# Phi, its ReLU and the value products moved within a head pair, and the routing logits computed through four column groups of TensorE

**Trace summary.** One profiled execution on the slowest core, in us unless ns is written; L12 is line 12 of the kernel. 1 busy time (PEld: TensorE's weight loads), 2 busy tenths in 40 slices (PEclk: granted clock), 3 DMA queues, 4 the chain that ended last, 5 costly groups with the idle time before them and its releaser, 6 DMA issues.

```text
span 1005.2 us, 16736 instructions
## 1 busy us (share of the span) xinstructions
PE 978.6 (97%) x5424; PEld 811.9 (81%) x5425; DVE 650.6 (65%) x1254; ACT 501.5 (50%) x1050; POOL 465.1 (46%) x333
## 2 busy tenths in 40 slices
PE   7999999899989999999999999999999999999998
PEld 4667767576768888888888878999999999999997
DVE  4787676877866544444444448777777777777664
ACT  5877677677531412002220156565565565655653
POOL 4665585667684985205735157232332322322222
PEclk8999999999999999999999999999999999999999
DMA  9554464462674935215571210010010110100000
GB/s 215 139 146 131 119 198 129 138 210 82 229 256 150 360 126 169 84 42 197 206 307 42 73 54 0 2 64 0 2 63 1 32 32 1 63 1 1 32 1 32
DMA packets 51015, 103.73 MB, mean 103 GB/s; under 512 B 7424, under 2 KB 16640, under 8 KB 50432
## 3 DMA queue, kind: packets, MB, share of 16 engines
q1 hardware_dynamic: 35216, 58.06, 19.7%
q10 hardware_dynamic: 12816, 35.33, 9.7%
q0 software_dynamic: 2912, 9.44, 2.8%
HBM read 82.62 MB, written 20.19 MB: 102 GB/s over the span
## 4 chain that ended last, share of the span: by engine, by line
PE 83%; DVE 9%; DMA 2%; issue 2%; POOL 1%; ACT 1%; SPq 1%; DVEq 0%; ACTq 0%; POOLq 0%
PE scores L1655 6%; PE scores L1657 6%; PE scores L1656 6%; PE average L1563 4%; PE average L1565 4%; PE average L1564 4%; PE scores L1554 4%; PE scores L1553 4%; PE average L1444 4%; PE scores L1552 4%; PE average L1672 2%; PE mix L1673 2%; PE turned L1672 2%; PE average L1673 2%; PE turned L1673 2%
## 5 line engine op out<-in xcount | busy, mean ns | idle before, releaser
L643 POOL TENSOR_TENSOR g_lo<-g,g_hi 128x384 fp32r<-128x384 f32 x96 | 98.0, 1020 | 274.9 <-ACT g_hi L865 274.3
L606 POOL TENSOR_TENSOR ring<-ring 128x2048 fp32r<-128x2048 f32 x28 | 128.2, 4628 | 94.0 <-ACT ring L794 77.5
L794 ACT ACTIVATE ring<-ring 128x2048 fp32r<-128x2048 f32 x28 | 52.2, 1908 | 175.9 <-PE average L1565 75.7
L1655 PE MATMUL scores<-yt_hi,w_in_hi 128*128 128x384 f32 x384 | 131.1, 341 | 1.7 <-DVE yt_lo L1298 1.7
L1657 PE MATMUL scores<-yt_hi,w_in_lo 128*128 128x384 f32 x384 | 129.5, 337 | 0.0
L855 ACT ACTIVATE sq<-scores 128x384 f32<-128x384 f32 x96 | 47.2, 491 | 164.2 <-PE scores L1657 164.2
L1656 PE MATMUL scores<-yt_lo,w_in_hi 128*128 128x384 f32 x384 | 128.8, 335 | 0.0
L1290 DVE COPY_PREDICATED ser<-big,th 128x384 f32<-128x384 int32 x96 | 119.2, 1241 | 3.3
L1285 DVE TENSOR_TENSOR ser<-ser,sq 128x384 f32<-128x384 f32 x96 | 55.9, 582 | 95.9 <-ACT ser L858 95.9
L669 ACT ACTIVATE prob<-scores,nmx 128x128 f32<-128x128 f32 (+3 forms) x128 | 66.4, 526 | 46.3 <-DVE nmx L945 46.0
L1552 PE MATMUL scores<-ring,xt_hi 128*128 x200 | 80.8, 404 | 1.4 <-DVE xt_lo L1137 0.8
(11 more groups left out here) (291 smaller groups left out, 2494.5 us busy)
## 6 DMA issues: line engine op xcount, KB each, us to landing
ring<-in_w ACTq DMA_DIRECT2D x12, 2048.0 KB, 9.5
q_sb<-in_qt SPq DMA_DIRECT2D x46, 288.0 KB, 4.1
k_sb<-in_kt SPq DMA_DIRECT2D x32, 288.0 KB, 4.2
xin<-x_sorted SPq DMA_DIRECT2D x27, 256.0 KB, 2.7
y_sorted<-y_sb SPq DMA_DIRECT2D x25, 256.0 KB, 2.3
v_sb<-in_v SPq DMA_DIRECT2D x16, 256.0 KB, 2.7
ring<-in_w SPq DMA_DIRECT2D x8, 512.0 KB, 5.0
ring<-in_w SPq DMA_DIRECT2D x2, 2048.0 KB, 10.0
```

Of the source, the lines that this page charges most:

```text
L606: pool.tensor_tensor(ring[:, ring_at(k), 1, part], ring[:, ring_at(k), 1, part].bitcast(F32), ring[:, ring_at(k), 0, part].bitcast(F32), A ...
L643: pool.tensor_tensor(g_lo[:, t % GRING, :], g32[:, t % 2, :], g_hi[:, t % GRING, :].bitcast(F32), ALU.subtract).then_inc(g_lo_ok, 1)
L1655: mm(ff_h(t), w_h, yt_hi[:, j % 2, c, :], start=c == 0, stop=False)
```

**Old kernel.**

- time, median of 3 runs (lowest to highest): 1007.68 us (1006.66 to 1008.74)
- the profiled execution: its time, its span: 1007.01 us, 1005.2 us
- TensorE matmul busy: 978.6 us (97%)
- VectorE busy: 650.6 us (65%)
- ScalarE busy: 501.5 us (50%)
- GpSimd busy: 465.1 us (46%)
- in the 200 us from 60 to 260 us (attention): granted clock: 0.96 to 1.00 in each 40 us

**Reference program.**

```python
# attention: B=4, H=8, S=576, D=64
scores = where(causal, -1e9, (1/sqrt(D)) * q @ k.T)
a = exp(scores - scores.max(-1)); a /= a.sum(-1) + 1e-9
local = a @ v
phi = lambda x: where(x > 0, x, exp(x) - 1.0) + 1.0
mem_out = (phi(q) @ M_prev) / (phi(q) @ z_prev + 1e-6)
g = 1 / (1 + exp(-beta))
x = g * mem_out + (1 - g) * local          # then [2304 tokens, 512]
# mixture: 8 experts, 512 -> 1024 -> 512
logits = x @ w_gate; e_idx = argmax(logits, axis=1)
gate_w = softmax(logits)[e_idx]; eom = sigmoid(x @ w_output_gate)
out[t] = gate_w * eom[t, e] * (relu(x[t] @ w1[e]) @ w2[e])
# dense: 512 -> 2048 -> 512
h = x @ w_in; y = (h - tanh(h)) @ w_out
```

**Modification.**

- `phis` (VectorE) is done at step 0 of its pair (step 1 for the first) and no longer at step 3; its ReLU is done by ScalarE right behind the exponential, and no longer by GpSimd. GpSimd's `k_rest(n)` now waits for the phi of the pair before.
- `weights_l` (VectorE) is done at step 2 of the next pair and no longer at step 4 of its own; its first operation is in two halves.
- `average(n - 1, [0])` is no longer at the end of step 0 but joined to `[1]` in step 1.
- In `score` both masks of a step follow both heads' products for steps 2 and 3.
- In `back` the last tile has all 128 rows (the rest are zeros).
- The logits: `part` takes the weights, padded to 32 columns, as the stationary operand of four products, one per chunk of 128 of the model dimension, each in a column group of its own; ScalarE copies the partial sums out (`move_part`), and `logit` sums the four groups and turns them back in one product with a 0/1 matrix. `part` runs at step 1, `logit` at step 2 of the routed pairs. In the last batch `logit` runs one tile behind `part`.

```diff
             def k_rest(n):
                 pool.wait_ge(rounded, n * 2 + 1)
+                pool.wait_ge(phi_ok, n)
...
-            def relu_q(n):
-
-                pool.wait_ge(q_exp, n + 1)
-                pool.tensor_scalar(q_sb[:, n % 2, :], q_sb[:, n % 2, :], 0.0, None, ALU.max).then_inc(q_relu, 1)
...
                 act.activation(qexp[:, :], q_sb[:, n % 2, :], ACT.Exp).then_inc(q_exp, 1)
+                act.wait_ge(q_exp, n + 1)
+                act.activation(q_sb[:, n % 2, :], q_sb[:, n % 2, :], ACT.Relu).then_inc(q_relu, 1)
...
+            def move_part(b, half, bank):
+
+                act.wait_ge(part_done, 2 * b + half)
+                w = sum(rows(i) for i in ROUTE[half])
+                if b or half == 2:
+                    act.wait_ge(logit_ok, 2 * b + half - 1)
+                act.activation(part_sb[:, 2 * P:2 * P + w], bank[:, 0:w], ACT.Copy).then_inc(part_ok, 1)
...
                     m = n * QT + i
+                    if 0 <= b < B - 1 and half in ROUTE and i == 1:
+                        move_part(b, half, s_ps[m % 2][1])
                     if m + 1 < NP * QT:
                         exps(m + 1)
...
+            dve.tensor_reduce(chosen[:, :], ident[:, :].rearrange("p (c e) -> p e c", e=GROUP)[:, 0:2 * E, :], AX.X, ALU.add)
...
-                dve.scalar_tensor_tensor(wts[:, p, :, 0:2], sums[:, p, :, :], 1e-9, inv_l[:, n % PAIRS, :, :], ALU.add, ALU.mult
-                                         ).then_inc(wts_l, 1)
+                for h in range(2):
+                    each = dve.tensor_scalar(wts[:, p, :, h], sums[:, p, :, h], 1e-9, inv_l[:, n % PAIRS, h:h + 1], ALU.add, ALU.mult)
+                each.then_inc(wts_l, 1)
...
-                    if n < NP and i == (3 if n < NP - 1 else 4):
+                    if n < NP and i == (1 if n == 0 else 0):
                         phis(n)
+                    if i == 2 and 1 <= n < NP:
+                        weights_l(n - 1)
...
-                    if i == 4 and n < NP:
+                    if i == 4 and n == NP - 1:
                         weights_l(n)
...
-                        if i >= 2:
+                    if i >= 2:
+                        for h in range(2):
                             last = mm(s_ps[p][h][:, i * P:W], identb[:, :], maskb[:, :], start=False, stop=True)
...
-            def logit(i, buf, bank, a):
+            def part(i, bank):
 
                 R = rows(i)
                 for c in range(CD):
-                    last = mm(bank[0:R, a:a + 2 * E], xlt[:, buf, c, 0:R], wgo_sb[:, c, :], start=c == 0, stop=c == CD - 1)
+                    last = mm(bank[c * GROUP:(c + 1) * GROUP, 0:R], wgo_sb[:, c, :], xlt[:, i % 4, c, 0:R], start=True, stop=True,
+                              tile_position=(0, c * GROUP))
                 return last
 
-            def logits_of(b, half):
+            def logit(b, i, bank, a):
+
+                return mm(bank[:, a:a + 2 * E], part_of(b, i), chosen[:, :], start=True, stop=True)
+
+            def parts_of(b, half, bank):
 
                 if b == 0 and half == 1:
                     pe.wait_ge(c_dma, 16)
+                pe.wait_ge(xl_act, b * QT + (2 if half == 1 else QT))
+                for r, i in enumerate(ROUTE[half]):
+                    last = part(i, bank[:, r * P:(r + 1) * P])
+                last.then_inc(part_done, 1)
+
+            def logits_of(b, half):
+
+                if b == 0 and half == 1:
                     pe.wait_ge(l_clear, 1)
-                pe.wait_ge(xl_act, b * QT + (2 if half == 1 else QT))
+                pe.wait_ge(part_ok, 2 * b + half)
                 for i in ROUTE[half]:
-                    last = logit(i, i % 4, m_ps, LOGITS + i * 2 * E)
+                    last = logit(b, i, m_ps, LOGITS + i * 2 * E)
                 last.then_inc(logit_ok, 1)
...
-                    if routed and half in ROUTE and i in (1, 2):
-                        pe.wait_ge(xl_act, b * QT + (0 if half == 1 else 3) + i)
+                    if routed and half in ROUTE and i == 1:
+                        pe.wait_ge(xl_act, b * QT + (1 if half == 1 else 4))
+                    if routed and half in ROUTE and i == 2:
+                        pe.wait_ge(part_ok, 2 * b + half)
                     if m + 1 < NP * QT:
                         score(m + 1)
+                    if routed and half in ROUTE and i == 1:
+                        parts_of(b, half, s_ps[m % 2][1])
...
                     if 1 <= n <= NP:
-                        if i == 1:
+                        if i == 1 and n < NP:
+                            average(n - 1, [0, 1])
+                            average_first(n - 1)
...
                     if 1 <= n <= NP:
-                        if i == 0:
-                            average(n - 1, [0])
                         if i == 3:
                             back(n - 1, 1)
...
-                logit(i, i % 4, t_ps[1], i * 2 * E).then_inc(logit_ok, 1)
+                part(i, last_part(i)).then_inc(part_done, 1)
+                if i:
+                    pe.wait_ge(part_ok, 2 * (B - 1) + i)
+                    logit(B - 1, i - 1, t_ps[1], (i - 1) * 2 * E)
+            pe.wait_ge(part_ok, 2 * (B - 1) + QT)
+            logit(B - 1, QT - 1, t_ps[1], (QT - 1) * 2 * E).then_inc(logit_ok, 1)
```

More of the change, by code:

```diff
@@ L53 @@
 G2_LAG = 4
+GROUP = 32
 TURNS = {7: 0, 9: 1, 11: 2, 13: 3}
@@ L98, in build @@
         gates = sb("gates", [P, 2, H], F32)
-        inv_l = sb("inv_l", [P, PAIRS, QT, 2], F32)
+        inv_l = sb("inv_l", [P, PAIRS, 2], F32)
         inv_g = sb("inv_g", [P, PAIRS, 2], F32)
         shift = sb("shift", [P, 2], F32)
-        wgo_sb = sb("wgo_sb", [P, CD, 2 * E], F32)
+        wgo_sb = sb("wgo_sb", [P, CD, GROUP], F32)
+        chosen = sb("chosen", [P, 2 * E], F32)
         table = sb("table", [P, 4, TABLE], I32)
@@ L157, in build @@
         mz_sb = sb("mz_sb", [P, 2, 2, D + 1], F32)
-        phi = sb("phi", [P, 2, S], F32)
+        phi = sb("phi", [P, 2, QT * P], F32)
         prob = sb("prob", [P, 2, 1024], F32)
@@ L162, in build @@
         wts = sb("wts", [P, 2, QT, 4], F32)
-        ot_sb = sb("ot_sb", [P, S], F32)
+        ot_sb = sb("ot_sb", [P, QT * P], F32)
         mixed = sb("mixed", [P, 2, 4, D], F32)
@@ L201, in build @@
         qexp = sb("qexp", [P, S], F32)
-        assert place[0] <= 229368
+        spare = place[0]
         place[0] = end_weights
@@ L213, in build, with part_of @@
         assert place[0] <= 229368
+        place[0] -= QT * P * 4
+        part_sb = sb("part_sb", [P, QT * P], F32)
+        assert place[0] - 3 * P * 4 >= spare
+        def part_of(b, i):
+            at = i * P if b == B - 1 else (i - ROUTE[1 if i < ROUTE[2][0] else 2][0] + 2) * P
+            return part_sb[:, at:at + P]
         place[0] = place_of(RING - 1)
@@ L273, in build @@
         r_order, r_slots = sem("r_order"), sem("r_slots")
+        part_done, part_ok = sem("part_done"), sem("part_ok")
         scattered, filled, first_filled = sem("scattered"), sem("filled"), sem("first_filled")
@@ L300, in build, with last_part @@
         VM = 4 * 16
+        def last_part(i):
+            return [s_ps[0][0], s_ps[0][1], s_ps[1][0]][i % 3][:, 0:P]
         last_banks = [s_ps[1][1], o_ps[1], o_ps[0], s_ps[1][1], o_ps[1]]
@@ L362, in _ @@
             load_v(1)
-            sp.dma_start(wgo_sb[:, :, :], wgo.rearrange("(c p) e -> p c e", p=P)).then_inc(c_dma, 16)
+            sp.dma_start(wgo_sb[:, :, 0:2 * E], wgo.rearrange("(c p) e -> p c e", p=P)).then_inc(c_dma, 16)
             def next_k2(n):
@@ L500, in _ @@
             pool.memset(q_st[:, :, 0, S:S + D].bitcast(F32), 0.0)
+            pool.memset(wgo_sb[:, :, :], 0.0)
             pool.memset(mz_sb[:, :, :, :], 0.0).then_inc(c_pool2, 1)
@@ L565, in _ @@
             for n in range(NP + 2):
-                if n < NP:
-                    relu_q(n)
                 if n >= 2:
@@ L735, in move_x @@
                 if b:
-                    act.wait_ge(logit_ok, 2 * b - 1 + (i == QT - 1))
+                    act.wait_ge(part_done, 2 * b - 1 + (i == QT - 1))
                 elif i == QT - 1:
-                    act.wait_ge(logit_ok, 1)
+                    act.wait_ge(part_done, 1)
                 act.activation(xlt[:, i % 4, :, 0:R], bank[:, :].rearrange("p (c r) -> p c r", c=CD)[:, :, 0:R], ACT.Copy).then_inc(xl_act, 1)
+            def move_part(b, half, bank):
[4 more added lines that the diff above has]
+                act.activation(part_sb[:, 2 * P:2 * P + w], bank[:, 0:w], ACT.Copy).then_inc(part_ok, 1)
             for half in range(2):
@@ L783, in _ @@
             route_exps(0, B - 1)
[L784 to L789, removed]
+            act.wait_ge(phi_ok, NP)
+            for i in range(QT + 1):
+                if i < QT:
+                    act.wait_ge(x_flip, (B - 1) * QT + i + 1)
+                    act.wait_ge(part_done, 2 * (B - 1) + (1 if i == QT - 1 else 0))
+                    R = rows(i)
```

(54 more changed lines are left out.)

**Estimate beforehand.** It took nearly full TensorE and short turns through VectorE, with phi on the chain, to bound the attention stage; 5.5 + 3.5 + 0.5 - 1.5 = 8 us, from 1007.7 to 999.7 us, range 993.5 to 1005.

**Outcome.** Change in run time: +0.2%.

The changed kernel took 1009.03 us (median of 20 runs, 1007.04 to 1013.07) against 1007.47 us (20 runs, 1005.78 to 1009.42): 1.002 times the time before, 95% interval 1.0012 to 1.0029. It is slower by 0.2%.

A forecast was written before the change was run, and what follows sets the result against it.

The forecast's parts named there:

- the moved weights: Local-part weights on VectorE: leaving step 0 frees a place for phi, so little should come back; no cost given for their new place.
- The phi part: Attention stage, VectorE: phi leaving step 3, with the later first value product, was expected to give back 5.5 us.
- the 6.6 us of waits at the scalings: Attention stage: TensorE's waits for VectorE's scaling, 4.6 and 2.0 us, taken as the most phi and the join give back.
- ScalarE's new work: ScalarE's added ReLU, 678 ns per pair, and one copy per half batch: 1.5 us of new waits allowed.
- The logits: TensorE logits in three batches: 0.2 us saved a tile, 3.5 us over 15 tiles; about 0.5 us more in the last batch.
- The narrow products in four column groups: Logits on TensorE: the eight narrow instructions a tile overlap in column groups and take an estimated 0.4 us.
- The last batch: Logits following one another on TensorE: gains about 0.5 us in spite of one more copy.

**Why the prediction was wrong.**

The forecast was 999.7 us, 8 us faster; measured were 1009.03 us, 1.6 us slower. The main cause is that the change puts a tiny VectorE operation, the sums of the exponentials times the gate (10 elements a partition), to a place where in most pairs of heads GpSimd's 2.66 us subtraction of Q's low part is running. VectorE's operation is held until that instruction ends. With this operation alone put back at its old place the change took 994.9 us and was faster than the kernel before by 1.1% (ratio 0.9888, 0.9871 to 0.9905). With it alone moved to the new place, the kernel before rose from 1008.0 to 1019.8 us.

**The step that failed: the moved weights have no term in the sum.** The prediction used their leaving only for phi ("at step 0 phi takes the place that the weights of the local part leave free, so little should come back there") and put their new place at nothing, without a reason. Phi's own move went well (its part alone gave 11.3 us); the new place of the weights cost 14.1 us. In VectorE's order it lies between the copy and the row maxima (`nmx`) shown here, and the trace of the kernel before already had GpSimd's subtraction there. Timeline before, 75 to 79.3 us, VectorE and GpSimd (start us, us):

```profile
76.11 0.56 DVE L957 COPY pt<-turned 128x384 f32<-128x384 f32 x1 [0.53 <-PE turned L1417]
76.61 2.64 POOL L529 TENSOR_TENSOR q_st<-q_sb,q_st 64x1152 fp32r<-64x1152 f32 x1 [0.97 <-ACT q_sb L715]
77.54 0.76 DVE L942 TENSOR_REDUCE nmx<-scores 128x1 f32<-128x576 f32 x1 [0.87 <-PE scores L1360]
...
78.40 0.17 DVE L983 RECIPROCAL wts<-wts 128x2 f32<-128x2 f32 x1
```

In the nine pairs that route no tokens and have the operation at its new place, the two small operations took 2.3 to 3.1 us, where the one operation before took 0.2 to 0.4 us. The row maxima, the scaling and TensorE behind them came late. TensorE's waits for the scaling rose from 8.2 to 11.7 us in the attention stage (the prediction counted two of their four rows before, 6.6 us), and a wait of 3.3 us came in the last batch, where the operation is held beside GpSimd's splitting of expert weights. With the operation back at its old place 3.0 us are left of these 15.0 us. VectorE's extra 21 us of busy time are nearly all this holding: 24.3 us from 60 to 260 us for the two halves, 4.1 us for the one operation before.

**What shows that it is the running GpSimd instruction.** The form of the operation was not the main cause: as one scalar_tensor_tensor it was held for 2.51 us and ended 0.03 us behind the subtraction, and the kernel took 1005.5 us. With the subtraction cut into four instructions of 0.77 us, the two halves ended with the second of them, after 1.43 us, and the kernel took 1001.8 us. The Trainium skill's page SBUF — State Buffer, section "Who interferes with whom", states it as a rule: VectorE and GpSimd share a port pair as an exclusive lock for a whole instruction, wanted by VectorE's tensor_scalar in a two-port mode and by its operations with two SBUF inputs against a GpSimd instruction that reads SBUF. The traces agree for both forms, and for the row maxima from PSUM, which took 0.76 us beside a running subtraction and 0.70 to 0.76 us elsewhere. They go beyond the rule in one point: beside GpSimd's splitting of expert weights, in instructions of 1.27 us one behind the other, one operation was held for 2.98 us and ended with the row, so the hold isn't always one instruction long.

**The phi part was undersized.** Counted for it and the joined first value product were 5.5 us, less 1.5 us for ScalarE's new work, with the 6.6 us of waits at the scalings as the most that it could give. Alone in the kernel before, this part gave 11.3 us. The waits of TensorE weren't the whole price. The first value product stood ahead of the scores of step 2; joined to the second, it lets them start 1.42 us after those of step 1 in place of 2.49 us, and that alone took the kernel from 1007.0 to 1000.9 us. With phi and the logits moved as well the join is worth nothing that can be told (995.4 us without it, 994.9 us with it). The chain of waits before showed this product in nearly every pair as TensorE's own work, not as a wait, so a sum of waits missed it.

**ScalarE's ReLU was cheaper than GpSimd's.** Put back on GpSimd, with the small operation at its old place, it cost 5.1 us more (1000.0 against 994.9 us). It took 1.65 us there and phi waited for it. What ScalarE's 0.69 us a pair cost by themselves no run shows, so the 1.5 us allowed for them stay untested.

**The logits were right in sum, in part by luck.** Counted were 3.5 us in three batches and 0.5 us in the last, 4 us; alone, with the masks and the last tile's full rows, the logits gave 4.4 us. On TensorE two tiles went from 1.89 to 1.05 us and three from 2.46 to 1.38 us, 5.8 us in three batches and not 3.5 us. The narrow products in four column groups do overlap: sixteen instructions of 128 columns took 0.58 us, where 0.8 us were estimated. Against that stood 2.2 us in which TensorE waited for the copied partial sums, and a last batch that lost time.

**The last batch gains nothing at the start of the experts.** From the first transposing product of its tokens to the first expert product it took 7.5 us before and 8.0 us after. TensorE's idle time ahead of the first expert product grew from 0.4 to 1.5 us. The granted clock from 270 to 280 us was 0.83 before and 0.66 after, but 0.83 again in the changed kernel with the weights as one operation, which has the same gap, so the gap alone doesn't set it. With the two register loads moved ahead, the gap closed, but TensorE then waited 3.4 us for the scattered tokens and the time stayed at 1009.4 us.

**The sum as measured.** The parts alone give 4.4 and 11.3 us, together 12.5 us. The place of the small operation takes 14.1 us back (1009.0 less 994.9 us). 14.1 - 12.5 is the 1.6 us by which the kernel got slower. This holds by the way the two differences are taken and is no proof of its own; each gain is known to 1.2 to 1.7 us.

**What to carry to other kernels.**

When a VectorE operation is moved, look in the timeline at what GpSimd runs at the new place: an operation of 0.2 us between SBUF tiles can cost 2.6 us there, and everything in VectorE's order behind it comes later. Where the two must run side by side, try GpSimd's long instruction in pieces: four gave back 7.3 us with nothing else changed. Look in the timeline whether the operation gets in between the pieces, since beside other rows of short instructions it was held to the end of the row. When the gain of a new order is estimated, a sum of recorded waits isn't an upper bound: work that stands ahead of the product that feeds another engine's chain is paid for too, though no wait shows it.

**What the runs showed of the hardware that was not expected.**

- A VectorE operation on 5 or 10 elements a partition took as long as was left of GpSimd's running subtraction, to within 0.02 to 0.15 us: 2.63 us, 2.51 us, 1.66 us when it started 1.04 us into it, 1.43 us for two of them beside pieces of 0.77 us.
- It can be held through several GpSimd instructions that follow one another: 2.98 us through parts or all of three, and with the operation at step 0 5.06 us through four of 1.27 us.
- Not every VectorE operation between SBUF tiles is held: the reciprocal on 2 elements took 0.17 us at 78.40 us in the kernel before, inside a subtraction that ran from 76.61 to 79.25 us.
- GpSimd waits as well. After the change, its addition of 64 rows took 1.10 us beside VectorE's phi (0.74 us) and ended 0.31 us behind it; it took 0.46 us before. Timelines from 86.5 to 89 us, VectorE and GpSimd:

```profile
87.40 0.74 DVE L1028 SCALAR_TENSOR_TENSOR phi<-qexp,q_sb 128x576 f32<-128x576 f32 x1
```

```profile
87.35 1.10 POOL L568 TENSOR_TENSOR x_sb<-mixed 64x128 f32<-64x128 f32 x1 [0.84 <-DVE mixed L1022]
```

- Cutting one GpSimd subtraction of 2.66 us into four makes it 3.08 us, 0.42 us more in all.
